# Attention scores from stacked halves of k: two matmuls for three, with q copied to both row halves

### What does this kernel compute?

```python
scores = scale * np.matmul(q, k.transpose(0, 1, 3, 2))    # B=2, H=8, S=768, D=64
keep = (pos[None, :] < n_global) | ((rel >= 0) & (rel < n_local))    # 8 global, 96 local keys
scores = np.where(keep, scores + bias, -1e9)
a = softmax(scores)
x = np.matmul(a, v)                      # -> (B, S, H * D)
...
x = x + relu(layernorm(x) @ w_ch1) @ w_ch2          # 512 -> 2048 -> 512
...
u = x + (relu(x.T @ w_tok1) @ w_tok2).T             # 768 -> 256 -> 768
out = u + relu(u @ w_ch1) @ w_ch2                   # 512 -> 1536 -> 512
```

### Which lines change?

k's high and low half are stacked in 128 rows (`kS`): for each head its 64 rows of one and 64 rows of the other. q's high half stands in both halves of the rows in one tile, its low half in another (`qD`), so that two matmuls give all four products of halves. ScalarE now copies k's high half for every tile, in two operations, and VectorE makes the low half in two, which cross from one half of the rows to the other. q's other copy is made by two DMA transfers for each tile from SBUF to SBUF, issued by ScalarE's queue; for the first tile q is loaded twice and turned by eight transposes in place of four. GpSimd no longer zeroes q's tiles, and moves k's window in one pass over `kS`. In the first steps the order of the extras q 1 and k 1 is swapped, and k's low half is made two steps after its transposes in place of one.

```diff
@@ -119,12 +119,10 @@
             vt = sb("vt", [P, 3, C], at=scratch)
             v_glob = sb("v_glob", [GLOB, C], at=scratch)
-            qT_hi = sb("qT_hi", [P, 2, PAIRS, 2, P], F32R, at=scratch)
-            qT_lo = sb("qT_lo", [P, 2, PAIRS, 2, P], F32R, at=scratch)
-            kT_hi = sb("kT_hi", [P, 2, PAIRS, W], F32R, at=scratch)
-            kT_lo = sb("kT_lo", [P, 2, PAIRS, W], F32R, at=scratch)
+            qD = sb("qD", [P, 2, 2, 2, PAIRS, P], F32R, at=scratch)
+            kS = sb("kS", [P, 2, PAIRS, 2, W], F32R, at=scratch)
             pen = sb("pen", [P, H, W], at=scratch)
             pen0 = sb("pen0", [P, H, P], at=scratch)
             probs = sb("probs", [P, 2, 2, W], at=scratch)
@@ -140,6 +138,7 @@
         ACC, H_BANK, S_BANK, T_BANK, O_BANK = 0, 4, 5, 6, 7
         H2_BANK, X_BANK, MIX_BANK = 4, 6, 4
+        Q0_BANKS = (3, 2)
         def s_bank(g):
             return 0 if g < ALONE and g % 2 == 0 else S_BANK
@@ -178,8 +177,8 @@
             if g >= ALONE:
                 kind, n = (("q", n + 1), ("x", n - 1), ("k", n + 1), ("", 0))[j]
-            elif 1 <= g < PAIRS:
-                kind, n = {1: ("q", 1), 3: ("q", 2)}.get(g, ("", 0))
+            elif g < PAIRS:
+                kind, n = {0: ("q", 1), 1: ("k", 1), 3: ("q", 2)}.get(g, ("", 0))
             elif g == ALONE - 1:
                 kind, n = "x", CT - 1
             else:
...
@@ -339,7 +339,7 @@
             v_v = v.rearrange("b h (t p) d -> b t p h d", p=P)
             def load_q(n):
-                if n:
+                if n >= 2:
                     sp.wait_ge(q_turned, n)
                 sp.dma_start(q_raw[:].rearrange("p (h d) -> p h d", h=H), tile_of(q_v, n)).then_inc(q_loaded, 16)
@@ -405,7 +405,7 @@
                 sp.dma_start(dense_m[head, tile].rearrange("o u p d -> p (o u d)"), dense_out[:]
                              ).then_inc(dense_stored, 16)
-            load_q(0)
+            sp.dma_start(q_twice[:, :, 0, :], tile_of(q_v, 0)).then_inc(q_loaded, 16)
             load_k(0)
             load_v(0)
             sp.dma_start(gain[:], g_ln.partition_broadcast(P)).then_inc(gain_loaded, 16)
@@ -461,12 +461,6 @@
             nc.gpsimd.affine_select(out=back_of_window, in_=rel, compare_op=ALU.is_ge, fill=FAR, base=P,
                                     pattern=[[-1, W]], channel_multiplier=1).then_inc(iotas_ready, 1)
-            def zero_q(par):
-                for half in (qT_hi, qT_lo):
-                    zeros = nc.gpsimd.memset(half[:, par].rearrange("p b a c -> p (b a c)").bitcast(F32), 0.0)
-                zeros.then_inc(q_zeroed, 1)
             def penalties(table, dist):
                 for pair in range(PAIRS):
@@ -474,10 +468,8 @@
                         p = nc.gpsimd.tensor_scalar(table[:, h, :], dist, slopes[h], 1.0, ALU.mult, ALU.mult)
                     p.then_inc(pen_ready, 1)
-            zero_q(0)
             pool.wait_ge(dist_ready, 1)
             penalties(pen0, dist_of_first)
-            zero_q(1)
             pool.wait_ge(dist_ready, 2)
             penalties(pen, dist_of_window)
             outside = outside_window(pool)
@@ -514,13 +506,12 @@
                     pool.wait_ge(scores_ready, PAIRS * (n - 1))
                     pool.wait_ge(k_window, n - 1)
-                for kT in (kT_hi, kT_lo):
-                    new, old = kT[:, n % 2], kT[:, (n + 1) % 2]
-                    if i:
-                        at = P if i == 1 else 0
-                        nc.gpsimd.tensor_copy(new[:, :, 0:GLOB], old[:, :, at:at + GLOB])
-                    copy = nc.gpsimd.tensor_copy(new[:, :, GLOB:P], old[:, :, P + GLOB:W])
+                new, old = kS[:, n % 2].rearrange("p b a c -> p (b a) c"), kS[:, (n + 1) % 2].rearrange("p b a c -> p (b a) c")
+                if i:
+                    at = P if i == 1 else 0
+                    nc.gpsimd.tensor_copy(new[:, :, 0:GLOB], old[:, :, at:at + GLOB])
+                copy = nc.gpsimd.tensor_copy(new[:, :, GLOB:P], old[:, :, P + GLOB:W])
                 copy.then_inc(k_window, 1)
             def patch_v(n):
@@ -571,9 +562,17 @@
         @block.tensor
         def _(pe):
             def turn_q(n, bank):
-                pe.wait_ge(q_loaded, 16 * (n + 1))
+                pe.wait_ge(q_loaded, 16 * (n + 2))
                 for a in range(PAIRS):
                     mm = pe.transpose(ps[:, bank, a * P:(a + 1) * P], q_raw[:, a * P:(a + 1) * P], ident[:])
+                mm.then_inc(q_turned, 1)
+            def turn_q_twice(banks):
+                pe.wait_ge(q_loaded, 32)
+                for a in range(2):
+                    for b in range(PAIRS):
+                        mm = pe.transpose(ps[:, banks[a], b * P:(b + 1) * P],
+                                          q_twice[:, 2 * b + a].rearrange("p r d -> p (r d)"), ident[:])
                 mm.then_inc(q_turned, 1)
             def turn_k(n, bank):
@@ -610,6 +609,7 @@
                     pe.wait_ge(kT_ready, n + 1)
                     if n:
                         pe.wait_ge(k_window, n)
+                        pe.wait_ge(q_doubled, 32 * n)
                 last = g - 2 if g < ALONE else g - 1
                 if last >= 0:
@@ -617,9 +617,9 @@
                 first = n % T == 0
                 w = P if first else W
                 for a in range(2):
-                    mm = three(pe, ps[:, s_bank(g), a * w:(a + 1) * w], qT_hi[:, n % 2, pair, a, :],
-                               qT_lo[:, n % 2, pair, a, :], kT_hi[:, n % 2, pair, W - w:W],
-                               kT_lo[:, n % 2, pair, W - w:W], True, True)
+                    for half in range(2):
+                        mm = pe.matmul(ps[:, s_bank(g), a * w:(a + 1) * w], qD[:, n % 2, a, half, pair, :],
+                                       kS[:, n % 2, pair, a, W - w:W], start=half == 0, stop=half == 1)
                 mm.then_inc(scores_ready, 1)
             def turn_probs(g):
...
@@ -691,7 +691,7 @@
                 mm.then_inc(dense_valued, 1)
-            turn_q(0, e_bank(0))
+            turn_q_twice(Q0_BANKS)
             turn_k(0, T_BANK)
             with pe.If(outside_window(pe)):
                 dense_tiles(pe, dense_tile)
@@ -889,15 +889,37 @@
             def copy_q(n, bank):
                 act.wait_ge(q_turned, n + 1)
-                if n < 2:
-                    act.wait_ge(q_zeroed, n + 1)
+                for a in range(2):
+                    rows, from_bank = (slice(0, P), Q0_BANKS[a]) if n == 0 else (slice(a * D, (a + 1) * D), bank)
+                    c = nc.scalar.activation(qD[rows, n % 2, a, 0],
+                                             ps[rows, from_bank, :].rearrange("p (b c) -> p b c", b=PAIRS),
+                                             ACT.Copy, scale=-1.0 / D ** 0.5)
+                c.then_inc(q_hi_ready, 1)
+            def double_q(n):
+                act.wait_ge(qT_ready, n + 1)
+                for a in range(2):
+                    here, there = slice(a * D, (a + 1) * D), slice((1 - a) * D, (2 - a) * D)
+                    act.dma_start(qD[there, n % 2, a].bitcast(F32), qD[here, n % 2, a].bitcast(F32)
+                                  ).then_inc(q_doubled, 16)
+            def doubled_at(g):
+                for n in range(1, TT):
+                    e = turned_at[("q", n)]
+                    if g == (1 if e == 0 else e + 3 if e < ALONE else e + 2):
+                        double_q(n)
+            def copy_k(n, bank):
+                act.wait_ge(k_turned, n + 1)
                 for a in range(2):
                     rows = slice(a * D, (a + 1) * D)
-                    c = nc.scalar.activation(qT_hi[rows, n % 2, :, a, :],
-                                             ps[rows, bank, :].rearrange("p (b c) -> p b c", b=PAIRS),
-                                             ACT.Copy, scale=-1.0 / D ** 0.5)
-                c.then_inc(q_hi_ready, 1)
+                    c = nc.scalar.copy(kS[rows, n % 2, :, a, P:W],
+                                       ps[rows, bank, :].rearrange("p (b c) -> p b c", b=PAIRS))
+                c.then_inc(k_hi_ready, 1)
             def x_hi(n, bank):
                 act.wait_ge(one.xc_turned, n + 1)
@@ -908,6 +930,8 @@
                 kind, n = extra_of(g)
                 if kind == "q":
                     copy_q(n, e_bank(g))
+                elif kind == "k":
+                    copy_k(n, e_bank(g))
                 elif kind == "x":
                     x_hi(n, e_bank(g))
...
@@ -971,20 +995,23 @@
             act.dma_start(limits[:, 0:2], n_global.partition_broadcast(P)).then_inc(limits_loaded, 16)
             act.dma_start(limits[:, 2:4], n_local.partition_broadcast(P)).then_inc(limits_loaded, 16)
+            act.dma_start(q_twice[:, :, 1, :], q.rearrange("b h (t p) d -> b t p h d", p=P)[0, 0]).then_inc(q_loaded, 16)
             act.wait_ge(warm_set, 1)
             nc.scalar.activation(warm[:, 1:2], warm[:, 0:1], ACT.Exp)
             copy_q(0, e_bank(0))
-            act.wait_ge(k_turned, 1)
```

(42 more changed lines are left out.)

### What does the profiler show before the change?

How to read it: one execution, slowest core, us unless ns; L and a number is a source line. 1 busy time by engine, 2 the same in 40 slices (tenths; PEclk the granted TensorE clock), 3 DMA queues, 4 the chain that set the end, 5 groups by cost and what they waited for, 6 DMA issues and landing times.

```text
span 636.7 us, 8561 instructions
## 1 busy us (share of the span) xinstructions
PE 619.4 (97%) x3168; PEld 523.3 (82%) x3168; DVE 224.2 (35%) x515; ACT 236.8 (37%) x524; POOL 195.2 (31%) x212
## 2 busy tenths in 40 slices
PE   4999999999999999999999999999999999999997
PEld 3988788888888888888888888788888888888886
DVE  3489635243435443423331111863122212221112
ACT  3577564544444644443454445511111111111110
POOL 7445234343434343333667777400000000000000
PEclk9999999999999999999999999999999999999999
DMA  5544333342323242222545455100000100010001
GB/s 133 127 119 95 106 87 99 84 116 82 100 83 100 82 107 61 77 71 68 142 142 146 143 139 147 51 0 1 1 0 1 66 0 0 0 66 1 1 0 66
DMA packets 81590, 46.38 MB, mean 73 GB/s; under 512 B 39953, under 2 KB 72209, under 8 KB 81553
## 3 DMA queue, kind: packets, MB, share of 16 engines
q1 hardware_dynamic: 81264, 45.89, 26.1%
q10 hardware_dynamic: 288, 0.00, 0.0%
HBM read 42.73 MB, written 3.15 MB: 72 GB/s over the span
## 4 chain that ended last, share of the span: by engine, by line
PE 90%; DVE 4%; issue 2%; DMA 1%; ACT 1%; POOL 1%; ACTq 0%; DVEq 0%
PE ps L566 27%; PE ps L568 27%; PE ps L567 27%; PE ps L658 4%; PE ps L636 3%; DVE probs L1157 1%; PE ps L576 1%; PE ps L785 1%; PE ps L582 1%; PE ps L588 1%; DMA limits<-in_n_local 1%; POOL w_lo_a L504 1%; DVE qT_lo L1167 1%; DMA stage<-in_moe_w_ch 0%; ACT probs L921 0%
## 5 line engine op out<-in xcount | busy, mean ns | idle before, releaser
L504 POOL TENSOR_TENSOR w_lo_a<-stage,w_hi_a 128x512 fp32r<-128x512 f32 x94 | 121.8, 1317 | 168.5 <-ACT w_hi_a L887 167.8
L566 PE MATMUL ps<-xT_hi,w_hi_a 128*128 128x512 f32 (+1 forms) x240 | 96.6, 403 | 0.9 <-DVE xT_lo L1221 0.5
L566 PE MATMUL ps<-w_hi_a,hT_hi 128*128 128x512 f32 x232 | 94.0, 405 | 0.0
L568 PE MATMUL ps<-xT_hi,w_lo_a 128*128 128x512 f32 (+1 forms) x240 | 93.9, 391 | 0.0
L567 PE MATMUL ps<-xT_lo,w_hi_a 128*128 128x512 f32 (+1 forms) x240 | 93.4, 389 | 0.0
L568 PE MATMUL ps<-w_hi_a,hT_lo 128*128 128x512 f32 x232 | 90.8, 391 | 0.0
L567 PE MATMUL ps<-w_lo_a,hT_hi 128*128 128x512 f32 x232 | 90.7, 391 | 0.0
L1025 ACT ACTIVATE hT_hi<-ps 128x512 fp32r<-128x512 f32 x36 | 21.5, 598 | 170.2 <-PE ps L568 170.2
L1328 DVE SCALAR_TENSOR_TENSOR hT_lo<-ps,hT_hi 128x512 fp32r<-128x512 f32 x36 | 24.9, 691 | 149.4 <-ACT hT_hi L1025 149.4
L1236 DVE SCALAR_TENSOR_TENSOR hT_lo<-ps,hT_hi 128x512 fp32r<-128x512 f32 x48 | 33.2, 691 | 120.8 <-ACT hT_hi L957 120.8
L957 ACT ACTIVATE hT_hi<-ps 128x512 fp32r<-128x512 f32 x48 | 28.7, 598 | 113.0 <-PE ps L568 113.0
(11 more groups left out here) (105 smaller groups left out, 987.0 us busy)
## 6 DMA issues: line engine op xcount, KB each, us to landing
stage<-in_moe_w_ch SPq DMA_DIRECT2D x120, 256.0 KB, 2.9
q_raw<-in_q SPq DMA_DIRECT2D x12, 256.0 KB, 3.1
k_raw<-in_k SPq DMA_DIRECT2D x12, 256.0 KB, 3.1
vt<-in_v SPq DMA_DIRECT2D x12, 256.0 KB, 3.3
out<-x SPq DMA_DIRECT2D x12, 256.0 KB, 2.1
stage<-in_moe_w_tok SPq DMA_DIRECT2D x6, 256.0 KB, 2.8
gain<-in_moe_g_ln SPq DMA_DIRECT2D x1, 256.0 KB, 5.0
limits<-in_n_global ACTq DMA_DIRECT2D x1, 1.0 KB, 3.3
```

The costliest lines, as they stand in the source:

```text
L504: nc.gpsimd.tensor_tensor(w_lo(u), stage[:, u % 3, :], w_hi(u).bitcast(F32), ALU.subtract).then_inc(split, 1)
L566: pe.matmul(dst, a_hi, b_hi, start=first, stop=False)
L568: return pe.matmul(dst, a_lo, b_hi, start=False, stop=last)
```

### How long did it take before?

| what | value |
|---|---|
| time, median of 3 runs | 637.5 us (636.86 to 637.52) |
| the profiled execution: its time, its span | 638.45 us, 636.7 us |
| TensorE matmul (PE) busy | 619.4 us, 97% of the span |
| TensorE weight load (PEld) busy | 523.3 us, 82% |
| ScalarE (ACT), VectorE (DVE), GpSimd (POOL) busy | 236.8, 224.2, 195.2 us |
| TensorE's granted clock | full in all 40 slices |
| chain that ended last | PE 90%, DVE 4%, issue 2% |

### What happened to the run time?

The kernel now needs 2.9% more time.

The changed kernel takes 655.97 us (654.77 to 658.28) against 637.51 us: ratio 1.0294, 95% interval 1.0269 to 1.0320, so it is slower by 18.5 us where 4.8 us less was forecast.

A forecast was written before the change was run, and what follows sets the result against it. TensorE was taken as the bound in the rounds, VectorE and ScalarE as nearly full in the first steps. Terms: -6.7 + 1.2 + 0 + 0.7 = -4.8 us, giving 632.7 us, range 627.8 to 637.0.

The forecast's parts named there:

- The first stage: First 19 steps: 20 x 0.24 = 4.8 us of TensorE time saved, about the same put in waits, so zero.
- a whole round to land: In the rounds, the doubling transfers of q have a whole round to land; no cost was put for them.
- the sentence on the other side: First steps lose 6 us (k's low half waited for, doubled q late, ScalarE full), about 638.7 us; slower had chance 0.13.
- The rounds: 28 of 48 steps, two of six score matmuls dropped in each: 6.7 us less, 1.2 us given back.
- 1.2 us back at the k tiles: In the rounds, k's turned tile takes ScalarE's then VectorE's halves; TensorE stands 0.2 us for each of six k tiles.
- The start: At the kernel's start, k's low half becomes two half-row operations of 0.70 us where one was: 0.7 us later.
- Full engines: From 34 to 60 us VectorE is busy 22.99 and ScalarE 20.30 of 26 us, so little gain in first steps.
- savings eaten by waits: In the first 19 steps, 4.8 us of TensorE time saved is set against about the same in waits.

### Why was the prediction wrong?

**The main cause.** In the first 19 steps TensorE waits for the transfers that copy q to the other half of the rows: five waits, 15.7 us, once for each of the tiles 1 to 5 (some 2.8 us of the first would have gone on the bias anyway), and after each wait it runs its next steps at half the clock. With one eighth of the transfers' bytes (the scores then leave out part of the products) and everything else of the change in place the kernel took 639.57 us, 16.4 less than 655.97, and the stage from the first scores to the first MLP matmul 61.6 us in place of 79.6 (58.4 before the change).

**The step that failed.** The first stage was put at zero: 4.8 us of TensorE time saved, the same in waits, by the fullness of ScalarE and VectorE. It cost 21.25 us. The landing of the transfers was priced for the rounds alone ("a whole round to land"); for the first stage it stood only in the sentence on the other side, at 6 us with everything else in it. Yet a step there lasts 2 to 3 us, and the page of before has 2.9 to 3.3 us from issue to landing (the last column) for single loads of the same 256 KB:

```profile
k_raw<-in_k SPq DMA_DIRECT2D x12, 256.0 KB, 3.1
```

What the rows showed in its place:
- The transfers are issued late. Tile 2's q is turned at 30.66; its halves are done at 37.55 after ScalarE's and VectorE's other work, the issues come at 38.48 and 38.98, and the scores want it at 39.7 us. It lands near 43.3. No run issued them sooner, so what the late issue costs by itself isn't shown.
- They land late. In the first stage they took 3.5 to 8.9 us, in the rounds 4.1 to 5.6. They are issued in the same microseconds as the loads of k, q, v and weights, and the DMA engines are 0.89 busy from 36.4 to 43.5 us. With those loads cut to an eighth or a quarter the waits fell from 15.7 to 7.8 us and the time to 649.59 us. The Trainium skill, page "DMA: Bandwidth & Descriptors", section "Rules for kernel authors", says that spreading DMAs over issuing engines doesn't help bandwidth since all run on the same 16 DMA engines; the run with lighter loads agrees, with 5.1 to 7.2 us for tiles 3 and 4 coming down to 3.1 to 4.2.
- The clock. After the wait of 3.86 us the granted clock is 0.50 from 43.5 to 48 us, that is 1.2 GHz, and a step takes 3.40 us that took 1.81. Over the stage the same matmuls keep TensorE busy for 56.05 us with whole transfers and for 48.08 with an eighth of the bytes: 8.0 of the 18.0 us between the two are a slower pace. The other 10.0 are idle time: 14.3 more of waits for transfers, 4.3 less of other waits, which run out while TensorE waits for a transfer. The first MLP round adds 1.1 us (5.60 us from its first matmul to the next round's, 4.51 before). With TensorE turning a unit matrix during the waits the scores behind them took 0.72 us in place of 1.20, so without the idle time the slow pace isn't there; that kernel took 654.59 us, of which some 6.0 are fills that outlasted the transfers. The Trainium skill, page "Advanced Engine Details and Errata", section "Clock Domains", has TensorE's array clock gated to 1.2 GHz when idle; the rows around this wait agree. The wait of 4.05 us at the start of the kernel before left the record at 1.00, though the score matmuls stood 0.21 us apart until 26.5 us and 0.12 apart from 28.8 us on.

**The rounds: right.** 28 x 0.24 = 6.7 us less and 1.2 us back at the k tiles, so 5.5 us, was forecast. From the second round's first matmul to the token mixing the time fell from 321.9 to 316.6 us, 5.3 us. The stall after a k tile is 0.25 us where 0.2 was put.

**The start: right sign, too small.** It was put at 0.7 us for k's second low half; the first scores come 2.6 us later, as TensorE waits for the second load of q until 8.02 us in place of 4.60 and turns eight blocks. With the first q loaded once (on top of the cut transfers) the scores came 2.35 us earlier, but the time fell by 0.9 us only: by its trace, some of it is lost again at the next tile's transfer.

**Full engines: right, but not what decided.** Writing q's other copy with ScalarE and VectorE in place of the transfers took away all five waits and still gave 652.26 us, because the exponentials came late instead (11.7 us of waits). With an eighth of the bytes TensorE is busy in the first stage for 48.1 us in place of 54.4 before the change, so 6.3 us are saved where 4.8 were put, but its idle time without the waits for transfers is 12.2 us in place of 4.0: 8.2 us given back, a loss of 1.9. That part of the forecast, savings eaten by waits, was about right.

The sum in the changed kernel: 2.6 (start) - 6.3 (matmuls saved) + 8.0 (slower pace) + 15.7 (waits for transfers) + 3.9 (other waits, 7.9 in place of 4.0) + 1.1 (first MLP round) - 5.3 (rounds) = 19.7 us, as between the spans. The terms are differences between the same traces, so that they add up proves nothing; only the split of the saving from the slower pace takes a third kernel, the one with an eighth of the bytes.

### What carries over to other kernels?

A matmul saved is worth its time only where TensorE is the bound; in a stage that is a chain of short steps, ask of each new transfer when its data are ready, when it is issued in its queue, when it lands beside the loads of that moment, and when it is wanted. Here a transfer in such a chain cost the wait and, on TensorE, the slower clock after it. Moving the copy to engines that were nearly full there only renamed the wait.

### What was not expected of the hardware?

The record of the granted clock does not tell every slow stretch. From 14 to 31 us TensorE did the same 62 matmuls in the same busy time, 12.78 and 12.87 us, with a recorded clock of 0.53 in one kernel (an eighth of the bytes, k's low half sooner) and 1.00 in the other (an eighth of the bytes):

```profile
14.00:31.00 17.00, 12.78 (x62) 12.28 (x63) 6.41 (x29) 8.27 (x29) 6.81 (x11) 0.53 0.54 111
```

```profile
14.00:31.00 17.00, 12.87 (x62) 12.36 (x62) 6.20 (x26) 8.22 (x28) 6.70 (x11) 1.00 0.53 108
```

The length of a known group is the safer sign: four turnings of k took 1.06 us near 20 us in both kernels and 0.61 near 43 us. The kernel before did the same, 1.06 us at 14.89 and 0.61 at 39.21, though its record is full in every slice. And the transfers of 32 KB still took 3.2 us to land in the median, so cutting the bytes to an eighth took off only 2.0 of 5.2 us; tile 2's, issued 3.8 us after the last load, landed in 1.7 and 1.9 us.
